# One attention head at a time without feed-forward groups: how the row maxima travel, where the scores stand, and who splits q and k

## What was changed

In the 11 periods without groups (now "bare", with order lists of their own): the maxima are turned by five transpositions, each of one 128x1 column into one row of PSUM, and ScalarE copies that row straight into the operand; no DMA. The turned scores of heads 0 to 9 have four PSUM banks (the two of the groups too), and their probabilities alternate between two places. GpSimd splits q and k in place of ScalarE. In all periods: q's low part lies in the operand of the first of two products, and the maximum and the mask in rows of the second, so that one copy of 144 KB replaces one of 288 KB; q and k high parts have three places; the sums of two heads are inverted and broadcast together, and normalising comes one to three periods later. The first layer's weights are loaded by 12 DMAs of half a matrix's columns in place of 18 of 128 columns, from period 3 on. There are 36 periods in place of 35, 11 of them without groups as before, and the same 132 groups in them. A bare period has four idle matmuls in place of three; they write the bank of step 4 and are 320 columns wide in place of 512.

```diff
-LAG = {"x1": 1, "x2": 1, "x3": 1, "x4": 1, "vA": 2, "vB": 2, "vC": 2, "vD": 2, "take": 2, "sum": 2, "inv": 2, "inv_out": 2, "inv_in": 3,
-       "norm": 3, "norm_high": 3, "norm_low": 3, "split": -1, "load": -1, "load_v": -1}
-PE_PERIOD = ["vA", "vB", "vC", "s1", "s0", "vD", "x1", "fill", "x2", "G1", "s4", "x3", "fill", "fill", "x4", "G3", "m", "G2"]
-DVE_PERIOD = ["s0", "s1", "x1", "x2", "G1", "s4", "G3", "x3", "norm", "inv", "x4", "norm_low", "G2", "W1", "W2"]
-ACT_PERIOD = ["W1", "x1", "x2", "take", "G1", "G3", "x3", "x4", "m", "split", "norm_high", "G2", "W2"]
-POOL_PERIOD = ["split_v", "q_low", "k_low", "G1", "G3", "G2"]
-SP_PERIOD = ["load", "copy", "copy_q", "inv_in", "sum", "load_v", "G1", "m", "G3", "W1", "G2", "inv_out"]
-G_SLOTS = [0] * 11 + [5, 6, 5, 6, 5, 6, 5, 6] * 3
+LAG = {"x1": 1, "x2": 1, "x3": 1, "x4": 1, "vA": 2, "vB": 2, "vC": 2, "vD": 2, "take": 2, "sum": 2, "inv": 3, "inv_out": 3,
+       "inv_in": 4, "norm0": 5, "norm1": 4, "norm_high": 4, "norm_low": 4, "split": -1, "load": -1, "load_v": 0, "split_v": 1}
+FIRST_LAST = H - 1
+LAG["inv_soon"] = 3
+LAG = {"full": LAG, "bare": dict(LAG, sum=3, norm0=6, norm1=5, norm_high=5, norm_low=5)}
+PE_PERIOD = {
+    "bare": ["s1", "x1", "s0", "vA", "fill", "x2", "fill", "s4", "x3", "fill", "fill", "x4", "m", "vB", "vC",
+             "vD"],
+    "full": ["s1", "vA", "vB", "x1", "s0", "vC", "vD", "x2", "G1", "x3", "s4", "G3", "x4", "m", "G2"],
+}
+DVE_PERIOD = {
+    "bare": ["s1", "s0", "norm1", "s4", "x2", "inv", "x1", "x3", "norm0", "x4", "W1", "norm_low", "W2"],
+    "full": ["s0", "norm1", "norm0", "x1", "s1", "inv", "norm_low", "G1", "x2", "s4", "G3", "W1", "x3", "G2",
+             "x4", "W2"],
+}
+ACT_PERIOD = {
+    "bare": ["x1", "W1", "W2", "x2", "x3", "m", "x4", "norm_high", "take"],
+    "full": ["W1", "x1", "norm_high", "x2", "G1", "take", "split", "x3", "G3", "m", "x4", "W2", "G2"],
+}
+POOL_PERIOD = {
+    "bare": ["q_low", "k_low", "split_v", "split"],
+    "full": ["q_low", "k_low", "split_v", "G1", "G3", "G2"],
+}
+SP_PERIOD = {
+    "bare": ["load", "copy_k", "W1", "sum", "W2", "copy_q", "m", "inv_in", "load_v", "inv_out", "inv_soon"],
+    "full": ["inv_in", "load", "W1", "W2", "sum", "G1", "load_v", "inv_out", "copy_q", "copy_k", "m", "G3", "G2"],
+}
+G_SLOTS = [0] * 11 + [5, 5, 5, 6, 5, 5, 5, 5] + [6, 5, 6, 5, 6, 5, 6, 5] + [6, 5, 6, 5, 5, 5, 5, 5, 5]
 N_PERIODS = len(G_SLOTS)
+N_BARE = sum(g == 0 for g in G_SLOTS)
 G_FIRST = [sum(G_SLOTS[:n]) for n in range(N_PERIODS + 1)]
-assert N_PERIODS == N_MAIN + 3
+assert N_PERIODS == N_MAIN + 4
...
+LOADS = [(half, j, rows) for half in range(2) for j in range(3) for rows in range(2)] + list(range(N_W123, N_P1))
+N_WIDE = 6
+LATER = 16
+W_SPLIT = {8: (0,), 9: (1, 2), 10: (3, 4, 5), 11: (6, 7, 8, 9, 10), 12: (11, 12, 13, 14, 15, 16),
+           13: (17, 18, 19, 20, 21, 22, 23)}
+W_LOADS = {3: (0,), 4: (1,), 5: (2,), 6: (3,), 7: (4,), 8: (5,), 9: (6, 7), 10: (8, 9), 11: (10, 11, 12, 13),
+           12: (14, 15, 16, 17)}
...
-        qk_hm = sb("qk_hm", [P, 2, QK], F32R, at=att_at)
+        qk_hm = sb("qk_hm", [P, 3, QK], F32R, at=att_at)
         q_hm, k_hm = qk_hm[:, :, 0:PAD + S], qk_hm[:, :, PAD + S:]
-        q_lm = sb("q_lm", [P, 2, PAD + S], F32R)
         qk_at = place[0]
         qk_hl = sb("qk_hl", [P, 3, QK - PAD], F32R)
-        q_hh, k_lh = qk_hl[:, :, 0:S], qk_hl[:, :, S:]
+        q_hl, k_lh = qk_hl[:, :, 0:S], qk_hl[:, :, S:]
...
+        x_idle = x[:, 1].rearrange("p a k s -> p (a k s)")
+        pt = [(pt_h, pt_l), (x_idle[:, 0:PT_COLS], x_idle[:, PT_COLS:2 * PT_COLS])]
+        o_f = sb("o_f", [P, 4, S])
...
+        def step_bank(n, s):
+            p0, p1 = STEPS[s]
+            bank, cols = (ROOMY_BANK if n < ROOMY else T_BANK)[s], PT_AT[p1] - PT_AT[p0]
+            return (T_ps if bank < 2 else M_ps)[:, BANK * (bank % 2):BANK * (bank % 2) + cols]
         def step_at(s):
             p0, p1 = STEPS[s]
-            bank, cols = BANK * T_BANK[s], PT_AT[p1] - PT_AT[p0]
-            return slice(bank, bank + cols), slice(PT_AT[p0], PT_AT[p1])
+            return slice(PT_AT[p0], PT_AT[p1])
+        def pt_of(n):
+            return pt[n % 2 if n < ROOMY else 0]
...
-            def copy(n):
+            def copy_k(n):
                 sp.wait_ge(qk_high, n + 1)
-                sp.dma_start(qk_hl[D:P, n % 3, 0:2 * S].bitcast(F32),
-                             qk_hm[0:D, n % 2, PAD:PAD + 2 * S].bitcast(F32)).then_inc(qk_copied[n % 2], 16)
+                sp.dma_start(k_lh[D:P, n % 3, 0:S].bitcast(F32), k_hm[0:D, n % 3, 0:S].bitcast(F32)
+                             ).then_inc(qk_copied[n % 2], 16)
             def copy_q(n):
                 sp.wait_ge(q_low, n + 1)
-                sp.dma_start(q_hh[0:D, n % 3, :].bitcast(F32), q_hm[0:D, n % 2, PAD:].bitcast(F32)
+                sp.dma_start(q_hl[0:D, n % 3, :].bitcast(F32), q_hm[0:D, n % 3, PAD:].bitcast(F32)
                              ).then_inc(qk_copied[n % 2], 16)
             def maxima(n):
                 sp.wait_ge(m_high, n + 1)
-                sp.dma_start(q_lm[D:D + 1, n % 2, :].bitcast(F32), m_t[:, n % 2, :]).then_inc(m_loaded[n % 2], 16)
+                sp.dma_start(q_hm[MAX_ROW:MAX_ROW + 1, n % 3, :].bitcast(F32), m_t[:, n % 2, :]).then_inc(m_loaded[n % 2], 16)
...
             def sum_in(n):
+                pair = n // 2
                 sp.wait_ge(o_taken, n + 1)
-                sp.dma_start(sums[0:D, n % 2, :], o_f[D:D + 1, n % 2, :]).then_inc(sum_loaded[n % 2], 16)
+                sp.dma_start(sums[0:D, pair % 2, :], o_f[D:D + 1, n % 4 - 1:n % 4 + 1, :]).then_inc(sum_loaded[pair % 2], 16)
             def inv_out(n):
-                sp.wait_ge(inverted, n + 1)
-                sp.dma_start(inv_d[n, :].rearrange("(p c) -> p c", p=D), inv_sum[0:D, n % 2, :]).then_inc(inv_stored, 16)
+                pair = n // 2
+                sp.wait_ge(inverted, pair + 1)
+                sp.dma_start(inv_d[pair, :].rearrange("(p c) -> p c", p=D), inv_sum[0:D, pair % 2, :]).then_inc(inv_stored, 16)
             def inv_in(n):
-                sp.wait_ge(inv_stored, 16 * (n + 1))
-                if n >= 1:
-                    sp.wait_ge(x_normed, n)
-                sp.dma_start(inv_b[0:D, :], inv_d[n:n + 1, :].partition_broadcast(D)).then_inc(inv_loaded[n % 2], 16)
+                pair = n // 2
+                sp.wait_ge(inv_stored, 16 * (pair + 1))
+                if pair >= 1:
+                    sp.wait_ge(x_normed, 2 * pair)
+                sp.dma_start(inv_b[0:D, :], inv_d[pair:pair + 1, :].partition_broadcast(D)).then_inc(inv_loaded[pair % 2], 16)
...
+                if n >= N_BARE:
+                    nc.tensor.transpose(S_ps[0:NT, M_AT:M_AT + P], neg_max[:, 0:NT], ident[:]).then_inc(m_turned, 1)
+                    return
+                for t in range(NT):
+                    last = nc.tensor.transpose(S_ps[0:1, P * t:P * (t + 1)], neg_max[:, t:t + 1], ident[:])
+                last.then_inc(m_turned, 1)
             def turned_scores(n, s):
+                if n < ROOMY or (n == ROOMY and s < "3"):
+                    if n > 0:
+                        pe.wait_ge(pt_low[s], n)
+                elif s == "3":
+                    pe.wait_ge(pt_low["1"], n + 1)
+                elif s == "4":
+                    pe.wait_ge(pt_low["2"], n + 1)
+                else:
+                    pe.wait_ge(pt_low["3" if s == "1" else "4"], n)
                 if s == "1":
-                    if n == 0:
-                        pe.wait_ge(rows_copied, 32)
                     pe.wait_ge(qk_copied[n % 2], 32 * (n // 2 + 1))
                     pe.wait_ge(q_low, n + 1)
                     pe.wait_ge(k_low, n + 1)
-                    pe.wait_ge(m_loaded[n % 2], 16 * (n // 2 + 1))
-                if s == "3":
-                    pe.wait_ge(pt_low["1"], n + 1)
-                elif s == "4":
-                    pe.wait_ge(pt_low["2"], n + 1)
-                elif n > 0:
-                    pe.wait_ge(pt_low["3" if s == "1" else "4"], n)
+                    if n < N_BARE:
+                        pe.wait_ge(m_high, n + 1)
+                    else:
+                        pe.wait_ge(m_loaded[n % 2], 16 * ((n - N_BARE) // 2 + 1))
                 p0, p1 = STEPS[s]
                 runs = []
@@ -537,11 +615,12 @@
                         runs[-1][2] += m
                     else:
                         runs.append([j, q0, m])
-                at = step_at(s)[0].start
+                at = 0
                 for j, q0, m in runs:
-                    keys, o = slice(P * j, P * j + KEYS[j]), T_ps[0:KEYS[j], at:at + m]
-                    mm(o, k_lh[:, n % 3, keys], q_hh[:, n % 3, q0:q0 + m], start=True, stop=False)
-                    last = mm(o, k_hm[:, n % 2, keys], q_lm[:, n % 2, PAD + q0:PAD + q0 + m], start=False, stop=True)
+                    keys, o = slice(P * j, P * j + KEYS[j]), step_bank(n, s)[0:KEYS[j], at:at + m]
```

(114 more changed lines are left out.)

85 lines of the change are left out of this document (50 added, 35 removed).

## What the kernel has to compute

```python
# q, k, v: (4, 8, 576, 64) float32
scores = scale * np.matmul(q, k.transpose(0, 1, 3, 2))
mask = block_i >= block_j                       # blocks of 64 positions
scores = np.where(mask, scores, -1000000000.0)
scores = scores - np.max(scores, axis=-1, keepdims=True)
attn = np.exp(scores)
attn = attn / (np.sum(attn, axis=-1, keepdims=True) + 1e-09)
x = np.matmul(attn, v)                          # then heads side by side: (2304, 512)
h = np.maximum(np.maximum(x @ w1, x @ w2), x @ w3)   # 512 -> 768
x = h @ w_out                                        # 768 -> 512
h = x @ w_in                                         # 512 -> 2048
out = (h * np.cos(h)) @ w_out2                       # 2048 -> 512
```

## Where the time went without the edit

| what | value |
|---|---|
| time, median of 3 runs (range) | 927.55 us (926.74 to 928.93) |
| profiled execution: time / span | 925.54 us / 923.7 us |
| TensorE busy, whole span | 890.0 us (96%) |
| TensorE busy from 12 to 108 us (eight windows of 12 us added) | 72.5 of 96 us |
| TensorE busy from 120 to 455 us | all of it |
| same matmul (first of vA, 256 columns) of two successive heads | starts at 61.10 and 70.70 us |
| ScalarE's split of q and k (64x1152), 50 to 84 us | 1166 ns each |
| GpSimd's low part of q or k (64x576), 50 to 84 us | 1410 to 1414 ns each |
| DMA busy share, 12 to 108 us | 0.46 to 0.78 by window |

### Its profile

The page is one execution under the profiler, slowest core; times in us unless marked ns, Lnnn a source line. Parts: engine busy times, 40 slices in busy tenths (PEclk is TensorE's granted clock), DMA queues, the critical chain, the costliest instruction groups (busy, mean ns, idle before and its releaser), DMA issues.

```text
span 923.7 us, 15609 instructions
## 1 busy us (share of the span) xinstructions
PE 890.0 (96%) x5645; PEld 830.9 (90%) x5645; DVE 512.3 (55%) x1079; ACT 522.6 (57%) x1047; POOL 194.8 (21%) x204
## 2 busy tenths in 40 slices
PE   7777899999999999999999999999999999999997
PEld 5556799999999999999999998989999999999996
DVE  5566775554545545442102588576576576576564
ACT  4667764544545445341332588666566566566664
POOL 6444442442424424221444000000000000000000
PEclk9999999999999999999999999999999999999999
DMA  5776432333323333210510510200200200200000
GB/s 144 193 210 186 98 78 78 92 91 81 87 68 90 91 88 82 66 33 33 190 60 1 194 50 1 68 1 1 69 0 0 68 0 0 68 0 0 35 1 34
DMA packets 63030, 63.07 MB, mean 68 GB/s; under 512 B 28865, under 2 KB 45537, under 8 KB 62970
## 3 DMA queue, kind: packets, MB, share of 16 engines
q1 hardware_dynamic: 62826, 62.21, 24.3%
q10 hardware_dynamic: 144, 0.07, 0.0%
HBM read 38.34 MB, written 9.51 MB: 52 GB/s over the span
## 4 chain that ended last, share of the span: by engine, by line
PE 83%; DVE 4%; ACT 4%; DMA 4%; POOL 2%; SPq 2%; issue 2%; POOLq 0%; ACTq 0%
PE M_ps L583 8%; PE M_ps L584 8%; PE M_ps L585 8%; PE S_ps L665 4%; PE S_ps L664 4%; PE S_ps L663 4%; PE O_ps L641 3%; PE O_ps L639 3%; PE O_ps L640 3%; PE M_ps L641 3%; PE M_ps L639 3%; PE M_ps L640 3%; PE M_ps L593 3%; PE M_ps L595 3%; PE M_ps L594 3%; PE T_ps L543 2%
## 5 line engine op out<-in xcount | busy, mean ns | idle before, releaser
L583 PE MATMUL M_ps<-x,w_h 128*128 128x288 f32 x576 | 171.0, 297 | 0.0
L584 PE MATMUL M_ps<-x,w_l 128*128 128x288 f32 x576 | 169.6, 295 | 0.0
L585 PE MATMUL M_ps<-x,w_h 128*128 128x288 f32 x576 | 169.6, 294 | 0.0
L885 ACT ACTIVATE pt_h<-T_ps 128x448 fp32r<-128x448 f32 (+2 forms) x128 | 64.2, 502 | 92.7 <-PE T_ps L544 92.5
L583 PEld LDWEIGHTS M_ps<-x,w_h 128*128 128x128 f32 x576 | 108.1, 188 | 0.7
L584 PEld LDWEIGHTS M_ps<-x,w_l 128*128 128x128 f32 x576 | 108.1, 188 | 0.0
L585 PEld LDWEIGHTS M_ps<-x,w_h 128*128 128x128 f32 x576 | 108.0, 188 | 0.0
L965 ACT ACTIVATE away<-rest 128x384 f32<-128x384 f32 x96 | 50.5, 526 | 99.0 <-DVE rest L802 99.0
L709 DVE TENSOR_TENSOR pt_l<-T_ps,pt_h 128x448 fp32r<-128x448 f32 (+2 forms) x128 | 70.7, 555 | 58.2 <-ACT T_ps L886 57.1
L696 DVE TENSOR_REDUCE neg_max<-S_ps 128x1 f32<-128x448 f32 (+4 forms) x160 | 69.2, 481 | 53.7 <-PE S_ps L508 53.7
L665 PE MATMUL S_ps<-w_s,g_l 128*128 128x512 f32 x192 | 76.2, 397 | 0.0
(11 more groups left out here) (102 smaller groups left out, 2255.2 us busy)
## 6 DMA issues: line engine op xcount, KB each, us to landing
qk_hl<-qk_hm SPq DMA_DIRECT2D x32, 288.0 KB, 3.9
qk_raw<-qT SPq DMA_DIRECT2D x32, 144.0 KB, 3.3
qk_raw<-kT SPq DMA_DIRECT2D x32, 144.0 KB, 3.4
qk_hl<-qk_hm SPq DMA_DIRECT2D x32, 144.0 KB, 2.3
w_raw<-w SPq DMA_DIRECT2D x18, 256.0 KB, 3.4
inv_b<-inv_d SPq DMA_DIRECT2D x32, 144.0 KB, 3.0
y_d<-y_out SPq DMA_DIRECT2D x32, 144.0 KB, 1.8
y_raw<-y_d SPq DMA_DIRECT2D x6, 768.0 KB, 4.7
```

Of the source, the lines that this page charges most:

```text
L583: mm(o, w_h, x_h, start=k == 0, stop=False)
L584: mm(o, w_l, x_h, start=False, stop=False)
L585: last = mm(o, w_h, x_l, start=False, stop=k == KM - 1)
```

## Timing with the edit

Change in run time: -0.77%.

| | before | after |
|---|---|---|
| time, median of 18 runs each (range) | 927.82 us (926.40 to 928.99, and one run of 4922.14) | 920.31 us (915.26 to 924.89) |
| ratio after/before, 95% interval | | 0.9923 (0.9907 to 0.9939) |
| profiled execution: time / span | 925.54 / 923.7 us | 921.54 / 919.8 us |
| mean granted TensorE clock, profiled execution | 0.996 | 0.988 |
| first matmul of the first group | 105.0 us | 92.2 us |

The kernel became 0.77% faster, half of what was forecast. The after kernel also scatters more, and with the clock: its fastest run (915.26 us) had a mean granted clock of 0.996, its slowest (924.89 us) 0.984.

A forecast was written before the change was run, and what follows sets the result against it. TensorE was taken to bound the group periods, and a ring of waits with no engine full the bare ones: 927.5 - 17 (bare periods) + 2 (first-group wait) = 912.5 us. Forecast 913 us, 8 times in 10 between 904 and 922.

The forecast's parts named there:

- the term for that stage: First group: 2 us taken off the gain for a wait, its eighth head being normalised only within that period.
- the 17 of the forecast: Bare periods: 1.4 to 2.0 us saved in each of ten, about 17 us.
- That nothing in the group stage can shorten the run: Periods with groups: TensorE is busy all 12 us of its window and its matmuls stay, so no gain there.
- The strongest way to end slower: First-group waits for DMAs and weights, 1 us waits in 25 full periods, bare gain only 8 us: about 946 us; slower 0.06.
- a period of 7.6 to 8.2 us: Bare periods: expected length after the change, from about 9.6 us before.
- The terms against it: Bare periods: four more transpositions each, 0.1 to 0.2 us not overlapped apiece, so 0.4 to 0.8 us a period.
- 0.1 us back from the idle matmuls: Bare periods: four idle matmuls of 320 columns replace three of 512, returning about 0.1 us a period.
- The 18.3 us of waits for the low parts of the probabilities: Bare periods: TensorE's waits before values matmul (14.8 us) and turned scores (3.5 us) should mostly go with four banks, two places.
- 1.17 us a period of ScalarE's time: Bare periods: ScalarE gives up the split of q and k, 1.17 us a period, to GpSimd, which has room.

## Looking back

### Why the prediction was right in direction and wrong in size

The forecast was 913 us, 904 to 922; measured were 920.31 us. The range holds it, but the gain is 7.5 us where 15 were forecast. "Bare stage" is the time up to the first group, "group stage" the time from the first to the last projection matmul of the groups.

- **Main cause: the gain was made in the periods without groups and in great part given back in the stage with groups.** In the profiled executions the first group starts 12.8 us earlier (92.2 against 105.0 us), and the group stage then takes 409.8 us in place of 400.4. The step that failed is the term for that stage: the sum has 2 us, for one wait at its start, and nothing for the rest, because TensorE had no idle time there. It cost 9.4 us, 7.4 more than the sum has. In these two executions the bare stage also brought 4.2 us less than the 17 of the forecast, with the clock at its half for longer, and their spans differ by 3.9 us; by the medians, 7.5 us were gained. The wait at the start was sized rightly (2.3 us). That nothing in the group stage can shorten the run was true; but that TensorE never waited there said nothing of how near the other engines were to making it wait. The strongest way to end slower named late normalising, at a full 1 us in each of 25 periods; it was real, and concentrated in a few places.
- **Late normalising in pairs is the largest shown part of that loss.** With normalising put back to its earlier place in the lists, and its wait for the pair's inverse taken away (the division left out), the group stage took 405.2 us and the kernel 909.99 us, against 408.8 and 915.63 us for the nearest comparison, the changed kernel with more idle matmuls in its first two periods. At the first group the last two heads came late: VectorE waited 0.64 us for their inverse sums and did two other pieces of work before their last step. At the last period normalising stood ahead of the group's own copy in VectorE's list, and TensorE waited 1.7 us.
- **VectorE is full where the weights' low parts are made.** The change makes 18 of 24 in three periods with groups, against 14 in three before. VectorE was busy 11.80 of 12 us from 120 to 132 us. Writing zeros in place of these subtractions shortened the group stage by 1.7 us, from 408.8 to 407.1. Normalising (3.6) and weights together account for 5.3 us of the 8.4 by which 408.8 exceeds 400.4 us; normalising perhaps for more, since its kernel brought five new waits of 2.2 us in all. The other 3 us stay open. About as much of the stage's growth lies in no wait that the profile names, but in slots (from one matmul's start to the next) that are each a little longer. That the score matmuls read fewer rows is not the cause for the score matmul of 320 columns, the clearest of them: with 128 rows its slot was 231 ns all the same. In part time has only moved, since the slot of the turned scores of 320 columns fell from 230 to 146 ns (medians) with the new order of the work.
- **The clock was put at nothing in the sum, and cost some us, how many depending on the execution.** The profiled execution spent 20.5 us at 1.2 GHz against 6.8 before, 13.65 of them from 9.7 to 23.3 us, by the trace's record of the granted clock. Within the changed kernel's 18 runs the time follows the clock: 915.26 us at 0.996, 924.89 us at 0.984. Why the slow piece is so long stays open. TensorE had been busy 2.12 of the 4 us from 8 to 12 us, but only 1.60 of them before the change, where the clock fell at 12.6 us and came back after 3.4; and in the changed kernel with its score matmuls on 128 rows it was busy 2.21 of them, and the clock stayed at 1.00 up to 53 us. So the long piece comes in some executions and not in others of kernels that do nearly the same there. With eleven idle matmuls of 512 columns in each of the first two periods in place of four of 320, the kernel took 915.63 us (3.5 to 4.7 us less), and the first group started at 85.8 us. In the 18 runs of the three kernels that have them the clock was 0.990 to 0.997, in the 18 of the changed kernel 0.982 to 0.996; but two kernels without them (score matmuls on 128 rows, and early normalising) came to 0.990 to 0.998 in eight runs, and a third (one place, two banks) to 0.983 to 0.990 in ten. That the idle matmuls are what keeps the clock up is likely and not shown. The Trainium skill ("TensorE: Matmul & The Clock Gate", section "What's actually happening") gives these two levels and says that the idle state is the slow one and activity releases it; the trace agrees on the levels, with 48 matmuls from 12 to 24 us at 0.53 of the clock and 83 at 1.00.
- **The size of the gain in the bare stage was judged rightly.** The forecast had a period of 7.6 to 8.2 us in place of 9.6. From the first values matmul of one head to that of the tenth, nine periods took 9.1 us each before, 7.5 in the changed kernel and 7.1 with more idle matmuls. In that last kernel the bare stage was 19.2 us shorter than before (85.8 against 105.0 us), where about 17 were forecast. The terms against it were 0.4 to 0.8 us a period for the transpositions, measured at 0.6 us of busy time, and 0.1 us back from the idle matmuls, which took 0.2 us more instead. The 18.3 us of waits for the low parts of the probabilities went. But the banks and places did not bring it alone, and the forecast did not say what each part brings. Putting back one place, two banks and about the old order cost the whole gain (928.38 us) and moved the first group by 4.3 us to 96.5, or by 7 if the clock is counted; 8.5 us of the shorter bare stage stayed. Moving the split of q and k from ScalarE to GpSimd was no less important, where the forecast saw 1.17 us a period of ScalarE's time: with that alone put back, in the kernel with more idle matmuls, the kernel took 924.25 us, 8 to 9 us more, the first group started at 93.8 in place of 85.8 us, and TensorE waited 0.8 us for ScalarE once per head. The two were put back in different kernels and never together, so the two sums must not be added.

### What to carry to other kernels

A stage in which the bounding engine never waits is no proof that it can bear later or denser work on the others: look there for where a buffer or an operand is first needed, and keep what such an operand needs ahead of everything optional in the list of the engine that makes it. When a stage with gaps on TensorE is rearranged, look at the granted clock window by window, in more than one execution, before the sum is believed; the kernel with more idle matmuls in its gaps was 3.5 to 4.7 us faster here, half as much as the whole change. To tell where a gain went, cut both spans at one matmul that both kernels have, then compare the lengths of the pieces.

### What the runs showed of the hardware that was not expected

VectorE and GpSimd slow each other when both work out of SBUF. In the after kernel, from 119.8 to 122.8 us, two normalisings of 64x576 took 1.11 and 1.87 us, against 740 to 754 ns for all 32 in the kernel before; GpSimd's low parts took 1.66 and 1.83 us at the same time, against about 1.41. The normalisings of the whole kernel before and the two in this stretch (count, min/median/max ns), VectorE's list, then GpSimd's:

```profile
L716 DVE TENSOR_TENSOR x_f<-o_f,inv_b x32: 740/751/754, 35.4 to 429.6; 64x576 f32<-64x576 f32 x32
```

```profile
L803 DVE TENSOR_TENSOR x_f<-o_f,inv_b x2: 1110/1491/1872, 119.8 to 121.0; 64x576 f32<-64x576 f32 x2
119.84 3.01 DVE L803 TENSOR_TENSOR x_f<-o_f,inv_b 64x576 f32<-64x576 f32 x2
122.78 0.61 DVE L796 TENSOR_TENSOR pt_l<-T_ps,pt_h 128x448 fp32r<-128x448 f32 x1
```

```profile
118.68 1.66 POOL L1141 TENSOR_TENSOR qk_hl<-qk_raw,qk_hm 64x576 fp32r<-64x576 f32 x1 [0.17 <-POOL h_l L1156]
120.42 1.83 POOL L1129 TENSOR_TENSOR qk_hl<-qk_raw,qk_hm 64x576 fp32r<-64x576 f32 x1
```

The second normalising began at 120.98 us, while GpSimd's second subtraction ran, and ended 0.6 us after that one's end at 122.25; the first ended 0.6 us after GpSimd's end at 120.34. So each came out as if VectorE had stood still until GpSimd was done. The subtraction beside it that reads one operand from PSUM (pt_l) kept its 0.61 us while GpSimd was busy. The Trainium skill ("SBUF — State Buffer", section "Who interferes with whom") states that a VectorE instruction with two SBUF inputs contends with a GpSimd instruction that reads SBUF, and that one with at most one SBUF input does not; the trace agrees. The same holds for the weights' low parts: those of w_out took 1092 ns on average after the change and 756 ns before it. How much of the 9.4 us this slowing makes was not measured by itself.

The granted clock also differed between executions of one kernel, from 0.982 to 0.996 over the 18 of the after kernel, and the time followed it (correlation -0.84). A kernel with gaps near the start should be timed often before a difference of half a per cent is believed.
